# Batch 0's mixes placed earlier in TensorE's order, two of them in y's banks, and softmax norms and kept weights moved to other slots

### What does this kernel compute?

```python
def sm_attn(qq, kk, vv):
    s = scale * qq @ kk.T            # per head
    a = softmax(s)                   # max subtracted, sum + 1e-9
    return a @ vv
p_packed = sm_attn(p, k, v)
x = sm_attn(q, p_packed, p_packed)   # 4608 x 512
h = x @ w_in                         # 512 -> 2048
g = maximum(h, 0) + alpha * minimum(h, 0)
y = g @ w_out                        # 2048 -> 512
out = (silu(y @ w_gate) * (y @ w_val)) @ w_down   # 512 -> 1536 -> 512
```

### What does the change do?

All that moves is order, and the place of some data. In START the first mix of batch 0 stands ahead of the second half's scores in TensorE's order, and the mixes (n, half) = (1, 0), (1, 1) and (2, 0) ahead of the first h tile; (2, 1) stays at slot 0, and those of n = 3 at slots 2 and 3. The two of n = 1 are written to banks 2 and 3 of `acc` in place of `side`, and y's first tile waits for their copies. In the later slots norm2 of (2, 1) comes four slots earlier, that of the odd batches' first chunk two slots later, the last second attention three slots later, and two sets of weight sums move from slot 98 to 87 and from 162 to 170 and use the staging area of y, as one did before.

```diff
--- before.py
+++ after.py
@@ -119,10 +119,11 @@
     BACK[at + (norm - early if norm == 3 else norm)].append(("norm2", b, c))
 
 
-for _n in range(2, 4):
-    for _half in range(2):
-        FRONT[2 * _n - 4 + _half].append(("mixA", 0, _n, _half))
-        OUT[2 * _n - 4 + _half].append(("mixAout", 0, _n, _half))
+FRONT[0].append(("mixA", 0, 2, 1))
+for _half in range(2):
+    OUT[_half].append(("mixAout", 0, 2, _half))
+    FRONT[2 + _half].append(("mixA", 0, 3, _half))
+    OUT[2 + _half].append(("mixAout", 0, 3, _half))
 _second_attention(0, 1, 4, turn2=MID)
 BACK[9].append(("attn", 0, 1))
 _first_attention(1, 5, 7)
@@ -137,7 +138,7 @@
 BACK[42].append(("attn", 1, 1))
 _first_attention(3, 42, 7)
 _second_attention(2, 0, 44, turn2=MID)
-_second_attention(2, 1, 47, 9, MID)
+_second_attention(2, 1, 47, 5, MID)
 BACK[51].append(("attn", 2, 0))
 for _p in range(1, B // 2):
     _s = 64 * _p
@@ -147,8 +148,8 @@
             FRONT[_at].append(("mix", _p, _n, _q))
             OUT[_at].append(("mixout", "mix", _p, _n, _q))
     BACK[_s + 1].append(("attn", 2 * _p, 1))
-    _second_attention(2 * _p + 1, 0, _s + 10)
-    _second_attention(2 * _p + 1, 1, _s + 16)
+    _second_attention(2 * _p + 1, 0, _s + 10, 5)
+    _second_attention(2 * _p + 1, 1, _s + (16 if _p + 1 < B // 2 else 19))
     BACK[_s + 18].append(("attn", 2 * _p + 1, 0))
     BACK[_s + 32].append(("attn", 2 * _p + 1, 1))
     if _p + 1 < B // 2:
@@ -177,13 +178,13 @@
 
 
 
-KEEP_AT = [75, 98, 115, 120, 138, 151, 162, 179, 184, 204, 211, 216, 221, 226, 231, 236, 241, 246]
+KEEP_AT = [75, 87, 115, 120, 138, 151, 170, 179, 184, 204, 211, 216, 221, 226, 231, 236, 241, 246]
 assert len(KEEP_AT) == NKEEP
 
 SPREAD = 200
 
 
-STAGED = KEEP_AT.index(151)
+STAGED = [KEEP_AT.index(s) for s in (87, 151, 170)]
 EARLY_KEEPS = sum(s + 2 < SLOTS - 2 * NT1 for s in KEEP_AT)
 for _j, _s in enumerate(KEEP_AT):
     for _i, _off in enumerate((0, 1, 3, 4) if _s < SPREAD else (0, 0, 1, 2)):
@@ -194,11 +195,11 @@
     ("warm",), ("scale_p",), ("s1", 0), ("m1", 0), ("alpha",), ("e1", 0), ("s1", 1), ("t1", 0), ("m1", 1), ("rec1", 0),
     ("ev", 0), ("e1", 1), ("pk", 0, 0), ("t1", 1), ("rec1", 1), ("ev", 1), ("pk", 0, 1), ("sp", 0),
     ("pk", 1, 0), ("pT", 0), ("packT", 0), ("pk", 1, 1), ("sp", 1), ("s2", 0), ("pT", 1), ("packT", 1),
-    ("tr", 0), ("max", 0), ("exp", 0), ("s2", 1), ("sum", 0), ("tr", 1), ("no", 0), ("max", 1),
-    ("mixA", 0, 0, 0), ("mixAout", 0, 0, 0), ("attn0", 0), ("exp", 1), ("mixA", 0, 0, 1), ("sum", 1), ("no", 1),
-    ("mixAout", 0, 0, 1), ("attn0", 1), ("mixrest",), ("mixA", 0, 1, 0),
-    ("split", ("o", 0)), ("load0", 2), ("h", 0), ("gF", 0), ("mixAout", 0, 1, 0), ("h", 1), ("g", 0), ("gF", 1),
-    ("mixA", 0, 1, 1), ("split", ("o", 1)), ("mixAout", 0, 1, 1), ("load0", 3), ("split", ("o", 2)),
+    ("mixA", 0, 0, 0), ("tr", 0), ("max", 0), ("exp", 0), ("s2", 1), ("sum", 0), ("tr", 1), ("no", 0), ("max", 1),
+    ("mixAout", 0, 0, 0), ("attn0", 0), ("exp", 1), ("mixA", 0, 0, 1), ("mixA", 0, 1, 0), ("sum", 1),
+    ("no", 1), ("mixAout", 0, 0, 1), ("mixA", 0, 1, 1), ("mixA", 0, 2, 0), ("attn0", 1), ("mixrest",),
+    ("split", ("o", 0)), ("load0", 2), ("h", 0), ("gF", 0), ("mixAout", 0, 1, 0), ("h", 1), ("g", 0), ("mixAout", 0, 1, 1), ("gF", 1),
+    ("split", ("o", 1)), ("load0", 3), ("split", ("o", 2)),
 ]
 
 
@@ -579,7 +580,7 @@
             return 2 * T_HIGHS.index(step) + k + 1 if r == 0 else len(T_HIGHS) * (r + 1) + T_HIGHS.index(step) + 1
 
         def weight_sums(j):
-            return (f(2880, 1024) if j == STAGED else f(4224, 1024) if j < EARLY_KEEPS else late_sums[:, :])
+            return (f(2880, 1024) if j in STAGED else f(4224, 1024) if j < EARLY_KEEPS else late_sums[:, :])
 
 
         def g_of(s):
@@ -602,6 +603,10 @@
 
             rows2, half = T_PLACE.get(name, (0, 1))
             return yraw[:, 2 * rows2 + k.start:2 * rows2 + k.stop, half, 0:h]
+
+        def mix_bank(b, n, half):
+
+            return acc[:, 2 + half, :] if (b, n) == (0, 1) else side[:, half, :]
 
         scores = side[:, :, 0:CH]
         s1_banks = [scores, acc[:, 2:4, 0:CH]]
@@ -957,14 +962,17 @@
 
             def mix_a(e):
                 _, b, n, half = e
-                once.wait_ge(mix_split, MIX_NO[e] - 1)
+                if b or n > 2:
+                    once.wait_ge(mix_split, MIX_NO[e] - 1)
+                elif n == 2:
+                    once.wait_ge(mix_split, half + 1)
                 if b == 0:
                     once.wait_ge(both0_ready, half + 1)
                     once.wait_ge(w0_landed[n], 16 * KD)
                     if n > 1:
                         attention_out(e)
                     for i in range(2):
-                        mm = pe.matmul(side[:, half, :], both0[:, half, i, :], w0[:, n, 2 * half + i, :],
+                        mm = pe.matmul(mix_bank(b, n, half), both0[:, half, i, :], w0[:, n, 2 * half + i, :],
                                        start=i == 0, stop=i == 1)
                     mm.then_inc(mix_done, 1)
                     return
@@ -1017,6 +1025,9 @@
 
                     once.wait_ge(g_split, s + 1)
                     for m in range(KD):
+                        if s == 0 and m >= 2:
+
+                            once.wait_ge(mix_split, m + 1)
                         if j == 0:
                             once.wait_ge(y_copied_act if m % 2 == 0 else y_copied_dve, 2 * c if m >= 2 else 2 * c - 1)
                         mm = product(acc[:, m, 0:CH], hl(lambda x: w2[:, j, x, m * P:(m + 1) * P]),
@@ -1259,9 +1270,9 @@
                 else:
                     once.wait_ge(turned, ST * (b - 1))
                     once.wait_ge(rec_ready, 2 * (b - 1))
-                sums = before(e, "sums") // 2
-                if sums:
-                    once.wait_ge(*low_of(("s", sums - 2 if sums - 1 == STAGED else sums - 1, 1)))
+                beside = [j for j in range(before(e, "sums") // 2) if j not in STAGED]
+                if beside:
+                    once.wait_ge(*low_of(("s", beside[-1], 1)))
                 nc.scalar.activation(s1[:, half, :].rearrange("p (c n) -> p c n", c=2), scores,
                                      ACT.Exp, bias=nmax1[:, half:half + 1], accum_out=sum1[:, half:half + 1]
                                      ).then_inc(exp1_done, 1)
@@ -1295,7 +1306,8 @@
 
                     copy(mixed[:, 0, 0, 1, 0:256], side[:, 1, 0:256]).then_inc(mix0_high, 1)
                     at = 256
-                copy(mixed[:, b % 2, 0, half, at:(n + 1) * 512], side[:, half, at - n * 512:512]).then_inc(mix_high, 1)
+                copy(mixed[:, b % 2, 0, half, at:(n + 1) * 512], mix_bank(b, n, half)[:, at - n * 512:512]
+                     ).then_inc(mix_high, 1)
 
             def mix(e):
                 _, pair, n, q = e
@@ -1326,8 +1338,9 @@
 
             def y_copy(c):
                 once.wait_ge(y_stored, 16 * c)
-                if before(("sums", STAGED, 0), "ycopy") == c:
-                    once.wait_ge(*low_of(("s", STAGED, 1)))
+                for j in STAGED:
+                    if before(("sums", j, 0), "ycopy") == c:
+                        once.wait_ge(*low_of(("s", j, 1)))
                 for m in (0, 2):
                     once.wait_ge(y_bank_done, 3 * c + m + 1)
                     copy(ystage[:, m, :], acc[:, m, 0:CH]).then_inc(y_copied_act, 1)
@@ -1499,7 +1512,7 @@
                     a12, a21 = a21, a12
                 s1_, s2_, s3_, s4_ = [weight_sums(j)[:, 256 * i:256 * i + 256] for i in range(4)]
                 if half == 0:
-                    if j == STAGED:
+                    if j in STAGED:
                         once.wait_ge(y_stored, 16 * before(e, "ycopy"))
                     else:
                         once.wait_ge(turned, ST * firsts_before(e))
@@ -1675,7 +1688,7 @@
                     subtract(mixed[:, 0, 1, 1, 0:256], side[:, 1, 0:256], mixed[:, 0, 0, 1, 0:256]
                              ).then_inc(mix0_low, 1)
                     return
-                subtract(mixed[:, b % 2, 1, half, at:(n + 1) * 512], side[:, half, :],
+                subtract(mixed[:, b % 2, 1, half, at:(n + 1) * 512], mix_bank(b, n, half),
                          mixed[:, b % 2, 0, half, at:(n + 1) * 512]).then_inc(mix_split, 1)
 
             def mix_rest():
```

### Where does the old version spend its time?

The page is one execution under the profiler, slowest core; times in us unless marked ns, Lnnn a source line. Parts: engine busy times, 40 slices in busy tenths (PEclk is TensorE's granted clock), DMA queues, the critical chain, the costliest instruction groups (busy, mean ns, idle before and its releaser), DMA issues.

```text
span 1567.8 us, 24849 instructions
## 1 busy us (share of the span) xinstructions
PE 1554.8 (99%) x9330; PEld 1436.1 (92%) x9330; DVE 1111.7 (71%) x1954; ACT 710.5 (45%) x1426; POOL 176.2 (11%) x193
## 2 busy tenths in 40 slices
PE   9999999999999999999999999999999999999999
PEld 6999999999999999999988888888888889999999
DVE  4555669877898878887855686557765685677666
ACT  4665567555775557655622253223421251233223
POOL 2654331000100001014200000000000000000000
PEclk9999999999999999999999999999999999999999
DMA  7343223332543434347576766776666667877867
GB/s 271 115 130 123 77 90 100 120 120 100 175 142 122 149 115 162 112 169 280 195 240 204 241 199 196 236 236 214 182 235 221 223 201 254 305 262 250 291 203 222
DMA packets 132519, 293.16 MB, mean 187 GB/s; under 512 B 13472, under 2 KB 41136, under 8 KB 132400
## 3 DMA queue, kind: packets, MB, share of 16 engines
q1 hardware_dynamic: 120560, 249.08, 49.5%
q0 software_dynamic: 11840, 42.48, 7.1%
HBM read 239.61 MB, written 51.90 MB: 186 GB/s over the span
## 4 chain that ended last, share of the span: by engine, by line
PE 90%; DVE 7%; ACT 1%; issue 1%; DMA 0%; DVEq 0%; ACTq 0%
PE acc L1030 12%; PE h L817 9%; PE side L817 9%; PE h L819 9%; PE h L818 9%; PE side L818 9%; PE side L819 9%; PE acc L1034 6%; PE acc L817 5%; PE acc L819 5%; PE acc L818 5%; DVE piece L1485 2%; DVE mixed L1485 1%; DVE floats L1704 1%; DVE g L1485 1%
## 5 line engine op out<-in xcount | busy, mean ns | idle before, releaser
L1030 PE MATMUL acc<-g,w 128*128 128x288 f32 x1792 | 272.3, 294 | 0.0
L1030 PEld LDWEIGHTS acc<-g,w 128*128 128x128 f32 x1792 | 249.0, 188 | 0.0
L1369 ACT ACTIVATE rows_b<-side 128x512 f32<-128x512 f32 (+1 forms) x60 | 33.4, 556 | 285.6 <-PE side L819 285.6
L1168 ACT ACTIVATE g<-floats 128x288 fp32r<-128x288 f32 x192 | 85.3, 444 | 170.2 <-DVE floats L1704 121.6
L817 PE MATMUL h<-attn,mixed 128*128 128x288 f32 x512 | 157.5, 308 | 2.6 <-DVE g L1485 1.2
L1034 PE MATMUL acc<-g,w 128*128 128x288 f32 x896 | 156.1, 296 | 0.0
L819 PE MATMUL h<-attn,mixed 128*128 128x288 f32 x512 | 151.1, 295 | 0.0
L818 PE MATMUL h<-attn,mixed 128*128 128x288 f32 x512 | 151.0, 295 | 0.0
L1034 PEld LDWEIGHTS acc<-g,w 128*128 128x128 f32 x896 | 131.2, 188 | 0.0
L1168 ACT ACTIVATE piece<-floats 128x512 fp32r<-128x512 f32 (+3 forms) x217 | 128.7, 617 | 3.7 <-PE side L819 2.9
L1485 DVE TENSOR_TENSOR g<-floats,g 128x288 fp32r<-128x288 f32 x192 | 87.4, 455 | 51.1 <-ACT g L1168 49.8
(11 more groups left out here) (291 smaller groups left out, 3932.7 us busy)
## 6 DMA issues: line engine op xcount, KB each, us to landing
ring<-w_scratch SPq DMA_DIRECT2D x90, 512.0 KB, 4.3
wring<-d_scratch SPq DMA_DIRECT2D x168, 256.0 KB, 2.9
ring_c<-w_scratch SPq DMA_DIRECT2D x60, 512.0 KB, 4.0
w_scratch<-piece POOLq DMA_DIRECT2D x36, 512.0 KB, 3.8
floats<-w_in SPq DMA_DIRECT2D x64, 256.0 KB, 3.2
ring_b<-w_scratch SPq DMA_DIRECT2D x30, 512.0 KB, 5.0
d_scratch<-piece POOLq DMA_DIRECT2D x42, 256.0 KB, 3.8
ring<-d_scratch SPq DMA_DIRECT2D x42, 256.0 KB, 3.0
```

Source lines behind the costliest of these rows:

```text
L1030: pe.matmul(acc[:, m, 0:CH], w2[:, j, x, m * P:(m + 1) * P], g[:, s % 2, 0, :], start=False, stop=False)
L1168: return nc.scalar.activation(dst, src, ACT.Copy, **kw)
```

### How long did it take before?

| | |
|---|---|
| median of 3 runs | 1568.69 us (1568.65 to 1568.77) |
| profiled execution, its own time | 1569.57 us |
| its span in the profile | 1567.8 us |
| TensorE matmul busy | 1554.8 us (99%) |
| TensorE weight load busy | 1436.1 us (92%) |
| VectorE busy | 1111.7 us (71%) |
| ScalarE busy | 710.5 us (45%) |
| GpSimd busy | 176.2 us (11%) |
| granted TensorE clock | full in all 40 slices |

### Did it help?

The kernel needs nearly the same time, 0.36% less.

| | before | after |
|---|---|---|
| median | 1568.92 us (7 runs, 1568.65 to 1570.87) | 1563.98 us (7 runs, 1562.82 to 1565.86) |
| ratio of after to before | | 0.9964 (95% interval 0.9955 to 0.9974) |
| span of the profiled execution | 1567.8 us | 1562.3 us |
| TensorE matmul busy | 1554.8 us | 1551.6 us |

The account below looks back on a forecast made before the run. VectorE's softmax chain for the first two half heads was taken to bound the start, TensorE the rest. Start 2.0 plus middle 2.2 less collisions 0.4 gave 3.8 us, to 1564.9 us, range 1562.8 to 1567.5.

Parts of the forecast that it names:

- The start closes about 2.0 us: Batch 0's start, 19.75 to 32.69: TensorE has 11.3 us of work in 12.9; with the earlier gap filled, 2.0 us counted.
- The first mix ahead of the second half's scores delays them by about a us, without harm: In the start: scores about a us later, h near 28.9, but nothing behind it should be late.
- Copies to `mixed` are in time for y: In the start: copies, 0.6 us on ScalarE and 0.7 on VectorE, come before y's third and fourth bank are written.
- The middle brings 2.2 us, less 0.4 for new collisions: Moved norms remove middle waits of 1.10, 0.47, 0.31 us, probably a fourth last period: 2.2 us, less 0.4 for collisions.
- What TensorE gains in the first stage arrives at the end: Whole kernel: all of the 3.8 us gain lies on TensorE, which sets the end.
- Slower by collisions on VectorE, the strongest way to the other side: First mix delays scores, moved sums crowd VectorE: waits of a us in three periods, 1572 us; chance of slower 0.03.

### Why was the prediction right on the time, and where its sum was off?

The forecast was 1564.9 us within 1562.8 to 1567.5; 1563.98 us was measured. The main cause of the gain: TensorE sets the end, and it was made to wait less in its first stage, by 6.36 us of trace time. This is the lead of the kernel after: how much earlier than in the kernel before TensorE runs the same matmul, both counted from the first scores matmul of batch 0; 6.36 us is the lead at the y tile of slot 254, near the end of the stage. With each part of the change alone the lead was 2.13 us from the start (the earlier mixes of batch 0), 2.95 from the moved softmax norms and 1.27 from the two moved sets of weight sums, called the kept weights; the three add up to 6.35. By the medians of ten executions each, beside 31 of the kernel before, the parts alone brought 2.3, 2.6 and 1.0 us, the last within the noise.

- **The start closes about 2.0 us.** Right in mechanism and nearly in size: the lead at slot 1, behind all moved mixes, was 2.24 us, the same in the whole change and with the start alone. It was read as a budget: from the second half's scores on, TensorE had 11.3 us of work in 12.9 us, and an idle gap of 0.47 us ahead of them. With the fourth and fifth mix put back behind the first h tiles the gain was gone (0.18 us slower at slot 1) and TensorE waited 2.12 us for the low half of attn; so filling that wait is the cause: the early first mix and the third mix in y's bank, both still there, brought nothing without it. By the order of the lists y's banks are what lets the fill happen, though no run shows the same fill without them: in the two banks of `side` the fourth mix would wait for the copy of the second, which VectorE finishes only after the low half of attn, and the fifth for the copy of the third, which stands behind the first h tile in VectorE's order. The Trainium skill, in PSUM — Partial Sum Buffer, PSUM bank collisions raise a hardware error, has it that a bank must not be read by one engine while another writes it; no run here shows a collision, but in the trace before the third mix did wait for VectorE's copy out of its bank, 0.23 us in the matmul rows and 1.06 in those of the weight loads, where 0.24 is usual between two loads of a mix.
- **The first mix ahead of the second half's scores delays them by about a us, without harm.** Right. The scores ran at 20.34 instead of 19.75, that is 1.08 us later counted from the first scores, and VectorE took them up at 21.51, when it had just finished the first half's reciprocal, 0.1 us later than before by the same count. The first h tile, forecast near 28.9, started at 28.34 in the chain of waits, which is 28.83 counted as in the trace before. With the first mix put back behind them the lead was 0.73 us smaller: the idle gap of 0.47 us in the matmuls (0.7 in the weight loads) came back.
- **Copies to `mixed` are in time for y.** Right: y's first tile follows h without a wait, and the start's lead was still 2.13 us at slot 254. Nothing in the first stage ate it.
- **The middle brings 2.2 us, less 0.4 for new collisions.** This term, 1.8 us net, was too small: 2.95 us from the norms and 1.27 from the kept weights, 4.2 together. Of the norms, three waits were read right (1.10, 0.47 and 0.31 us; steps of 0.98, 0.48 and 0.35 us), but the last period was guessed from the one before it as one more wait, of about 0.3 us by what is left of the 2.2; it had three waits of 0.74, 0.34 and 0.42 us, and gave 1.17 us. The kept weights were booked only as a possible loss; the two places that they left had 0.58 + 0.18 and 0.54 + 0.18 us of waits, of which the traces gave back 0.90 and 0.87 us. Two new waits for VectorE appeared, one of 0.29 us between slots 170 and 173 (the lead fell by 0.42 us) and one of 0.31 us at slot 210, behind a moved norm (0.29 us of lead, measured with the norms alone): together 0.7 us, more than the 0.4 us of collisions in the sum.
- **What TensorE gains in the first stage arrives at the end.** Assumed, and not wholly so: the second stage took 1.35 us longer in the trace after, where TensorE's weight loads waited 3.4 us for transfers of weights instead of 1.8. In five other kernels with the same second stage, the three parts alone and two variants of the start, it was 0.3 us shorter to 0.3 us longer than before, with 1.5 to 2.3 us of such waits. Whether the earlier start of that stage costs this or it was one execution's scatter stays open. The misses partly cancelled: 2.4 us more in the middle and 0.2 in the start, against 1.35 in the second stage. That the time fell inside the stated range owes something to this: the whole lead of 6.36 us off the median of before would have been 1562.6 us, just below it.

Slower by collisions on VectorE, the strongest way to the other side, did not come true in size: new waits for VectorE did appear, but two of about 0.3 us in place of three of a us.

### What carries over to other kernels?

When one engine sets the end, lay its own work out against its own waits: add up the work in the stretch, compare it with the stretch, and move ready work ahead of the instruction that waits; freeing a buffer early pays only if something ready stands next in the queue. For periodic schedules look at every period in the waits of the weight loads, the last one too, where its neighbours differ. And for an element that the change takes away from a crowded slot, price the place that it leaves as well as the one that it goes to: the two sets of weight sums gave back 0.9 us each here, against 0.4 lost at a new place.

### What was not expected of the hardware?

The landing of the first inputs moved the whole start by up to 1.1 us between seven traces (first scores at 16.74 to 17.82 us) with the same code ahead of them, as much as some parts of the change are worth. Times of parts by medians (2.3, 2.6 and 1.0 us) and by marks in the trace (2.13, 2.95 and 1.27 us) agreed within 0.35 us, but only the marks told the smallest part from nothing. A granted TensorE clock of 0.999 of full speed in place of 1.000, as the mean of a whole execution, went with times 2.6 us longer in the kernel before (1571.76 against 1569.20 us, medians of 3 and of 28 executions). Short waits of TensorE show too small in the matmul rows: the one that cost 0.98 us ahead of slot 58 reads 1.10 us in the weight loads and 0.7 us in the matmuls.
